# Attention, experts and MLP in one kernel: experts' rows laid out batch by batch, weight splits in 31 pieces

### What does this kernel compute?

```python
def _attn_ref(q, k, v):                      # q, k, v: (4, 8, 1152, 64)
    q_pool = q.reshape(B, H, S // 2, 2, D).mean(axis=3)
    scores = (1.0 / np.sqrt(D)) * np.matmul(q_pool, k.transpose(0, 1, 3, 2))
    attn = softmax(scores)                   # max subtracted, sum + 1e-9
    return np.matmul(attn, v)

def _moe_ref(x, w_gate, wq, wk, wv, wo):     # x: (4, 576, 512), 4 experts of width 64
    logits = x @ w_gate                      # the two largest of 4, softmax over them: w
    for e in range(E):
        q, k, v = x @ wq[e], x @ wk[e], x @ wv[e]
        a = causal_softmax(q @ k.transpose(0, 2, 1) / np.sqrt(64))
        ye = a @ v @ wo[e]
        out += (w of e, or 0 where e is not chosen) * ye
    return out

def _moe2_ref(x, U, V, w_ch1, w_ch2):        # rank 32; w_ch1 (512, 2048), w_ch2 (2048, 512)
    h = x.transpose(0, 2, 1) @ U @ V
    u = x + h.transpose(0, 2, 1)
    return u + np.maximum(u @ w_ch1, 0.0) @ w_ch2

# reference: attention, heads side by side as (4, 576, 512), then _moe_ref, then _moe2_ref
```

### What was edited?

The output of attention is laid out as `[P, batch, tile, columns]` instead of `[P, tile, all columns]`. The odd buffers are placed in a new order over it: w2 and its two parts within the first two batches, `u_odd` and the high features within the first three, the low features behind. SyncE loads w2 of step 1 ahead of the saves of the last batch but one; when those are saved it loads the second group's rows and w1 of step 2, and then comes the save of the last batch. ScalarE waits for all saves ahead of its first ReLU of step 1 instead of ahead of the whole step. The weights are split in 31 pieces from head 1 on: the two copies per expert become one, the subtractions are halved; heads 28 and 29 have two pieces.

```diff
--- before.py
+++ after.py
@@ -67,7 +67,8 @@
     EARLY = 4
     ON_POOL = range(KT - 2)
 
-    SPLIT_FROM = 4
+
+    SPLIT_FROM = 1
     LATE = (KT - 2, KT - 1)
     SUM_STEPS = 2
 
@@ -250,6 +251,13 @@
 
         @block.gpsimd
         def _(pool):
+            def splits_of(h):
+
+                n = h - SPLIT_FROM
+                if n <= ready.SPLITS - 5:
+                    return range(max(n, 0), n + 1)
+                return range(2 * n - 27, min(2 * n - 25, ready.SPLITS))
+
             def copy_k_hi(h):
                 u = h % 2
                 pool.wait_ge(turn_freed, keys_before["kc", h] + 1)
@@ -300,8 +308,8 @@
                 if h + 3 < HEADS:
                     pool_queries(pool, nc.gpsimd, h + 3)
                 add_tiles(h)
-                if SPLIT_FROM <= h < SPLIT_FROM + ready.SPLITS:
-                    ready.split(pool, h - SPLIT_FROM)
+                for n in splits_of(h):
+                    ready.split(pool, n)
             pool.wait_ge(ready.w_split, ready.SPLITS)
             ahead.constants(pool)
             add_tiles(HEADS - 1, LAST_ON_POOL)
@@ -692,18 +700,19 @@
                 dve.wait_ge(sums_picked, 2 * h + 2)
                 nc.vector.reciprocal(sum_inv[:, :], sum_inv[:, :]).then_inc(inverted, 1)
                 dve.wait_ge(inverted, h + 1)
-                cols = slice(h * D, (h + 1) * D)
+                cols = slice(h % H * D, (h % H + 1) * D)
+                x_rows = x_all[:, h // H, :, :]
                 src = turn[:, 0:3 * P].rearrange("p (t a d) -> p a t d", a=2, d=D)
                 by = sum_inv[:, 0:QT - 1].rearrange("p (a t) -> p a t", a=2)
                 nc.vector.tensor_tensor(
-                    x_all[:, 0:QT - 1, cols].rearrange("p (a t) d -> p a t d", a=2),
+                    x_rows[:, 0:QT - 1, cols].rearrange("p (a t) d -> p a t d", a=2),
                     src[:, :, 0:2, :], by.unsqueeze(3).to_broadcast([P, 2, 2, D]), ALU.mult
                     ).then_inc(x_full, 1)
-                nc.vector.tensor_tensor(x_all[0:LAST, QT - 1, cols], src[0:LAST, 1, 2, :],
+                nc.vector.tensor_tensor(x_rows[0:LAST, QT - 1, cols], src[0:LAST, 1, 2, :],
                                         sum_inv[0:LAST, QT - 1:QT].to_broadcast([LAST, D]),
                                         ALU.mult)
                 dve.wait_ge(x_full, h + 1)
-                nc.vector.tensor_tensor(x_all[0:SHIFT, 2, cols], src[0:SHIFT, 0, 2, :],
+                nc.vector.tensor_tensor(x_rows[0:SHIFT, 2, cols], src[0:SHIFT, 0, 2, :],
                                         sum_inv[0:SHIFT, 2:3].to_broadcast([SHIFT, D]),
                                         ALU.mult).then_inc(x_ready, 1)
 
@@ -844,35 +853,40 @@
 
             e, step = n // 4, n % 4
             raw, hi, lo = (w[:, :, e, :] for w in (self.wqk_raw, *self.wqk))
+            chunks = slice(0, 2) if step == 2 else slice(2, 4)
             if step == 0:
                 ins = ops.tensor_scalar(raw[:, :, 0:HD], raw[:, :, 0:HD], float(HD) ** -0.5,
                                         None, ALU.mult)
             elif step == 1:
-                ins = ops.tensor_copy(hi[:, :, HD:], raw[:, :, HD:])
-            elif step == 2:
-                ins = ops.tensor_copy(hi[:, :, 0:HD], raw[:, :, 0:HD])
+                ins = ops.tensor_copy(hi, raw)
             else:
-                ins = split_lo(ops, lo, raw, hi)
-        elif n < 4 * E + 8:
-
-            half, step = (n - 4 * E) // 4, (n - 4 * E) % 4
-            raw, hi, lo = (w[:, 2 * half:2 * half + 2, :] for w in (self.wvg_raw, *self.wvg))
-            out, out_hi, out_lo = (w[:, half, :] for w in (self.wo_raw, *self.wo_s))
+                ins = split_lo(ops, lo[:, chunks, :], raw[:, chunks, :], hi[:, chunks, :])
+        elif n < 4 * E + 12:
+
+            half, step = (n - 4 * E) // 6, (n - 4 * E) % 6
+            vg, out = (self.wvg_raw, *self.wvg), (self.wo_raw, *self.wo_s)
             if step == 0:
+                raw, hi, _ = (w[:, 2 * half:2 * half + 2, :] for w in vg)
                 ins = ops.tensor_copy(hi, raw)
             elif step == 1:
-                ins = ops.tensor_copy(out_hi, out)
-            elif step == 2:
+                raw, hi, _ = (w[:, half, :] for w in out)
+                ins = ops.tensor_copy(hi, raw)
+            elif step < 4:
+                raw, hi, lo = (w[:, 2 * half + step - 2, :] for w in vg)
                 ins = split_lo(ops, lo, raw, hi)
             else:
-                ins = split_lo(ops, out_lo, out, out_hi)
-        elif n == 4 * E + 8:
+                cols = slice((step - 4) * self.DM // 2, (step - 3) * self.DM // 2)
+                raw, hi, lo = (w[:, half, cols] for w in out)
+                ins = split_lo(ops, lo, raw, hi)
+        elif n == 4 * E + 12:
             ins = ops.tensor_copy(self.V4[0][:, :], self.V4_raw[:, :])
         else:
-            ins = split_lo(ops, self.V4[1][:, :], self.V4_raw[:, :], self.V4[0][:, :])
+            at = (n - 4 * E - 13) * (self.SQ // 2)
+            cols = slice(at, at + self.SQ // 2)
+            ins = split_lo(ops, self.V4[1][:, cols], self.V4_raw[:, cols], self.V4[0][:, cols])
         ins.then_inc(done, 1)
 
-    SPLITS = 26
+    SPLITS = 31
 
 
 class Programs:
...
@@ -1118,7 +1132,10 @@
             sp.dma_start(hidden.u[0][:, :, :], u_rows[0:hidden.TILES * P, :].rearrange(
                 "(t p) n -> p t n", p=P)).then_inc(hidden.u_loaded[0], 16)
             hidden.load_w1(sp, 1)
+            hidden.load_w2(sp, 1)
             save(batches - 2)
+            sp.wait_ge(u_saved, 16 * QT * (batches - 1))
+            hidden.steps.sync(sp, first=True)
             save(batches - 1)
             hidden.steps.sync(sp)
 
@@ -1144,7 +1161,7 @@
             pool.wait_ge(made, 7)
             nc.gpsimd.memset(vals[0][LAST:, QT - 1, :], 0.0).then_inc(zeroed, 1)
             nc.gpsimd.memset(U2[LAST:, QT - 1, :], 0.0).then_inc(zeroed, 1)
-            nc.gpsimd.memset(x_all[LAST:, QT - 1, :], 0.0).then_inc(zeroed, 1)
+            nc.gpsimd.memset(x_all[LAST:, :, QT - 1, :], 0.0).then_inc(zeroed, 1)
             pool.wait_ge(zeroed, 3)
 
         def gpsimd(pool, first=False):
...
@@ -1735,12 +1752,14 @@
             at, op = place(at, f"operand{n}", [P, KC // 2, self.W], F32R)
             self.ops.append(op)
 
-        at, u1 = place(at_x, "u_odd", [P, self.TILES, DM])
-        at, hid01 = place(at, "hid_hi_odd", [P, 2, T], F32R)
-        at, hid11 = place(at, "hid_lo_odd", [P, 2, T], F32R)
-        at, w2_raw1 = place(at, "w2_odd", [P, 2, DM])
+
+        at, w2_raw1 = place(at_x, "w2_odd", [P, 2, DM])
         at, w2_hi1 = place(at, "w2_hi_odd", [P, 2, DM], F32R)
-        self.end_x, w2_lo1 = place(at, "w2_lo_odd", [P, 2, DM], F32R)
+        end_two, w2_lo1 = place(at, "w2_lo_odd", [P, 2, DM], F32R)
+        at, u1 = place(end_two, "u_odd", [P, self.TILES, DM])
+        end_three, hid01 = place(at, "hid_hi_odd", [P, 2, T], F32R)
+        self.end_x, hid11 = place(end_three, "hid_lo_odd", [P, 2, T], F32R)
+        assert end_two <= at_x + 2 * batch_size and end_three <= at_x + 3 * batch_size
         self.u, self.w_hi, self.w_lo = (u0, u1), (hi0, hi1), (lo0, lo1)
         self.w2_raw, self.w2_hi, self.w2_lo = (w2_raw0, w2_raw1), (w2_hi0, w2_hi1), (w2_lo0, w2_lo1)
         self.hid = ((hid00, hid01), (hid10, hid11))
...
@@ -1935,14 +1954,15 @@
                 sp.dma_start(hidden.u[g % 2][:, :, :], src[g, :, :, :]
                              ).then_inc(hidden.u_loaded[g % 2], 16)
 
-            hidden.load_w1(sp, 2)
-            sp.wait_ge(u_saved, saves)
-            for n in range(1, STEPS):
+            if first:
+
+                load_u(1)
+                hidden.load_w1(sp, 2)
+                return
+            for n in range(2, STEPS):
                 if n > 2:
                     hidden.load_w1(sp, n)
                 hidden.load_w2(sp, n)
-                if n == 1:
-                    load_u(1)
                 g = n // PAIRS
                 if g > 0 and n % PAIRS == 2:
                     save(g - 1, (0, HALF))
@@ -2110,7 +2130,6 @@
 
             if first:
                 return first_step
-            act.wait_ge(u_saved, saves)
             for n in range(1, STEPS):
                 g, p = n // PAIRS, n % PAIRS
                 last = p == PAIRS - 1 and g + 1 < GROUPS
@@ -2123,6 +2142,8 @@
                 copy_first(n)
                 next_inputs(0)
                 next_inputs(1)
+                if n == 1:
+                    act.wait_ge(u_saved, saves)
                 hidden_hi(n, 0)
                 next_inputs(2)
                 hi_of_w1(n + 1, 0)
@@ -2234,13 +2255,13 @@
 
         with ExitStack() as until_mlp:
             at_x = nc.sbuf_base
-            x_all = until_mlp.enter_context(nc.sbuf_tensor("x_all", [P, QT, HEADS * D], F32))
+            x_all = until_mlp.enter_context(nc.sbuf_tensor("x_all", [P, B, QT, H * D], F32))
             x_ready = until_mlp.enter_context(nc.semaphore("x_ready"))
```

(14 more changed lines are left out.)

### What does the profiler show before the change?

One profiled execution on the slowest core, in us unless ns is written; L12 is line 12 of the kernel. 1 busy time (PEld: TensorE's weight loads), 2 busy tenths in 40 slices (PEclk: granted clock), 3 DMA queues, 4 the chain that ended last, 5 costly groups with the idle time before them and its releaser, 6 DMA issues. The chain is left out here.

```text
span 1176.6 us, 19898 instructions
## 1 busy us (share of the span) xinstructions
PE 1120.3 (95%) x7088; PEld 928.5 (79%) x7088; DVE 810.7 (69%) x1573; ACT 620.0 (53%) x1228; POOL 686.5 (58%) x689
## 2 busy tenths in 40 slices
PE   6999999999999999997899989779999999999998
PEld 5877778777777777786778777568888888888897
DVE  5788888888888888857556565655548754686554
ACT  4666666666666566546565656633334333443331
POOL 5888989989899899734333425422344333633330
PEclk9999999999999999999999999999999999999999
DMA  8211122222222121001001012132122512223121
GB/s 208 62 59 51 47 59 62 61 61 62 62 61 62 32 61 41 22 6 32 2 1 42 1 36 75 43 118 86 53 72 68 171 55 67 72 77 105 56 68 54
DMA packets 76593, 71.47 MB, mean 61 GB/s; under 512 B 11856, under 2 KB 54864, under 8 KB 76496
## 3 DMA queue, kind: packets, MB, share of 16 engines
q1 hardware_dynamic: 75888, 69.90, 19.9%
q10 hardware_dynamic: 608, 0.30, 0.1%
HBM read 60.74 MB, written 9.44 MB: 60 GB/s over the span
## 5 line engine op out<-in xcount | busy, mean ns | idle before, releaser
L645 DVE TENSOR_REDUCE part_max<-psA 128x1 f32<-128x384 f32 x465 | 250.4, 556 | 58.3 <-PE psA L380 35.5
L574 ACT ACTIVATE pT<-psA 128x576 f32<-128x576 f32 x288 | 187.6, 652 | 159.1 <-PE psA L399 150.4
L271 POOL TENSOR_TENSOR pT<-pT 128x576 f32<-128x576 f32 x157 | 222.6, 1418 | 25.7 <-ACT pT L574 3.6
L2156 DVE TENSOR_TENSOR hidden_parts<-psC,hidden_parts 128x384 f32<-128x384 f32 x168 | 91.0, 554 | 129.2 <-PE psC L2004 119.6
L380 PE MATMUL psA<-kT,qT 128*128 128x384 f32 x465 | 165.6, 378 | 5.2 <-DVE part_max L645 4.7
L413 PE MATMUL psA<-pT,v_raw 128*64 128x288 f32 x1152 | 153.8, 412 | 0.0
L1829 POOL TENSOR_TENSOR w_raw<-w_raw 128x256 f32<-128x256 f32 x24 | 17.7, 736 | 215.0 <-DMA w_raw<-in_moe_w_ch 214.8
L390 PE MATMUL psA<-qT,kT 128*128 128x288 f32 x576 | 132.4, 311 | 0.0
L399 PE MATMUL psA<-qTm,kT 128*128 128x288 f32 x576 | 123.2, 295 | 0.5 <-ACT qTm L560 0.5
L413 PEld LDWEIGHTS psA<-pT,v_raw 128*64 128x64 f32 x1152 | 76.9, 136 | 53.2 <-issue 6.3
L390 PEld LDWEIGHTS psA<-qT,kT 128*128 128x128 f32 x576 | 98.5, 189 | 18.4 <-issue 14.0
(11 more groups left out here) (197 smaller groups left out, 2632.4 us busy)
## 6 DMA issues: line engine op xcount, KB each, us to landing
w_raw<-in_moe_w_ch SPq DMA_DIRECT2D x48, 256.0 KB, 3.1
k_raw<-in_k SPq DMA_DIRECT2D x32, 288.0 KB, 3.1
v_raw<-in_v SPq DMA_DIRECT2D x32, 288.0 KB, 2.8
q_raw<-in_q SPq DMA_DIRECT2D x31, 256.0 KB, 3.3
w_even<-in_moe_w_ch SPq DMA_DIRECT2D x12, 512.0 KB, 5.0
w_odd<-in_moe_w_ch SPq DMA_DIRECT2D x12, 512.0 KB, 4.9
u_rows<-x_all SPq DMA_DIRECT2D x16, 256.0 KB, 2.0
u_even<-u_rows SPq DMA_DIRECT2D x2, 1536.0 KB, 6.8
```

The lines of the kernel that those rows point to most:

```text
L271: nc.gpsimd.tensor_tensor(pT[:, KT, :], pT[:, KT, :], pT[:, j, :], ALU.add).then_inc(part_summed, 1)
L574: nc.scalar.activation(pT[:, j, :].rearrange("p (a c) -> p a c", a=2), scores[n % 2][:, :, 0:HALF], ACT.Exp, scale=0.5 * float(D) ** -0.5) ...
L645: nc.vector.tensor_reduce(part_max[u][:, t, c:c + 1], maxes[n % 2][:, 0:PIECE], AX.X, ALU.max).then_inc(max_freed[n % 2], 1)
L2156: nc.vector.tensor_tensor(to, session((k, n))[:, 0:W], other, ALU.add).then_inc(added, 1)
```

### How fast was the old version?

| | |
|---|---|
| Median of 3 runs | 1180.08 us (1177.22 to 1180.35) |
| The profiled execution's own time | 1178.35 us |
| Its span in the profile | 1176.6 us, mean granted clock 0.992 |
| PE (matmul) busy | 1120.3 us, 95% |
| PEld (weight load) busy | 928.5 us, 79% |
| DVE busy | 810.7 us, 69% |
| POOL busy | 686.5 us, 58% |
| ACT busy | 620.0 us, 53% |

### What was expected?

TensorE was taken to set the pace before and after, so only its idle and slow time could be won. The sum was 1180 - 6 (seam) - 2 (attention) = 1172 us, 8 times in 10 between 1167.5 and 1177.0.

### Faster or slower?

Faster: a run takes 1.0% less time than it did.

| | before | after |
|---|---|---|
| Median of 5 runs | 1180.35 us (1177.22 to 1181.82) | 1168.82 us (1166.03 to 1169.94) |
| Ratio of the times | | 0.9898 (95% interval 0.9884 to 0.9911) |
| Span in the profile | 1176.6 us | 1166.5 us |
| PE busy | 1120.3 us | 1118.7 us |
| DVE busy | 810.7 us | 807.6 us |

The account below looks back on a forecast made before the run.

Parts of the forecast that it names:

- The seam between experts and MLP: Between experts and feature mixing: loading w2 under the last batch removes TensorE's 4.5 us pause and 1.5 us behind it, 6.0 us.
- The estimate of 1.5 us for the low clock: Behind the seam's pause: some 3.9 us run at a lower clock, four matmuls taking 1.30 us for 0.87 us; loss 1.5 us.
- Attention: In attention: halved pieces, one per head, give back about half of TensorE's 4.7 us of waits for VectorE, 2 us.
- VectorE waits for its partial sums: In attention: VectorE waits for nearly full GpSimd's partial sums before reducing the next maxima; TensorE waits 10 times, 4.7 us.
- The rival for a slower time: Early loads delay saves, so the seam's pause stays; overfilled GpSimd costs about 1 us in five heads: 1185 us; slower 0.04.

### Why was the prediction right, and where it was not?

**The outcome.** I had forecast 1172.0 us with a range of 1167.5 to 1177.0 us; the kernel took 1168.82 us, 1.0% less than before. The main cause is that TensorE, which sets the pace, lost two kinds of stall: a pause between the experts and the MLP with a stretch at a low clock behind it (6.5 us in the traces), and most of the excess time of eight of the nine long heads in attention (5.2 us in the traces). With each part made alone the medians were 7.3 us and 5.3 us below the kernel before. That the total stayed in the range is in part luck: the sum of 8 us had one term right (6.0 us), one at less than half (2 us), and left out a stretch that took 1.6 us longer.

**The seam between experts and MLP: right, in mechanism and size.** I had argued that ScalarE, held by the late load of w2, keeps TensorE idle for 4.5 us, and that a low clock costs 1.5 us more behind it. The traces of before and after differ by 6.5 us from the first save of the last batch to the end. Over all profiles, this stretch took 395.1 to 396.1 us in the three kernels with every load late and 388.6 to 390.8 us in the six with every load early. When w2 alone was loaded late again, a pause of 3.43 us came back and the kernel took 1174.06 us. When ScalarE's wait alone was put back, it took 1168.37 us, as fast as the whole change. So it was the load, not the wait. The estimate of 1.5 us for the low clock was loosely worked out: four matmuls in 1.30 us where they take 0.87 us, over 3.9 us, make 1.3 us. The low clock was inferred from matmul durations; the granted clock confirms it. These are the windows of the kernel before (us, then busy us and count for PE, PEld, DVE, ACT, POOL, then the granted clock, DMA share and GB/s):

```profile
785.00:790.00 5.00, 3.60 (x16) 2.86 (x16) 0.70 (x2) 0.00 (x0) 0.00 (x0) 1.00 0.86 250
790.00:795.00 5.00, 1.76 (x7) 1.77 (x8) 0.56 (x1) 1.44 (x2) 4.54 (x5) 0.87 1.00 357
795.00:800.00 5.00, 5.00 (x21) 4.32 (x20) 2.54 (x4) 1.26 (x2) 0.72 (x1) 0.79 0.30 117
```

The clock column reads 0.87 and 0.79: (0.13 + 0.21) x 5 us = 1.7 us of full-speed time missing. In the changed kernel the same stretches read 1.00.

**Attention: right that the long pieces cost time, wrong in why, and too small.** I had said that GpSimd is nearly full (it was busy for 89% of the time from 30 to 510 us), that VectorE waits for its partial sums, and that halving the pieces gives back half of TensorE's 4.7 us of waits, 2 us. It gave back 5.2 us. A long piece is a GpSimd subtraction of 512 columns or more, which makes the low part of a weight in the background. The step that failed is "VectorE waits for its partial sums": the list of waits has no wait of VectorE for GpSimd anywhere in attention, before or after. VectorE's own instructions were longer. At the end of each head VectorE adds probability tiles in two instructions with both inputs in SBUF. In head 23 of the kernel before, VectorE:

```profile
390.91 1.89 DVE L666 SCALAR_TENSOR_TENSOR p_sum<-pT 128x576 f32<-128x576 f32 x1 [0.59 <-ACT pT L574]
392.90 2.00 DVE L671 TENSOR_TENSOR p_sum<-p_sum,pT 128x576 f32<-128x576 f32 x1
```

and GpSimd:

```profile
390.90 1.28 POOL L44 TENSOR_TENSOR wo_lo<-wo_raw,wo_hi 128x512 fp32r<-128x512 f32 x1
392.87 1.41 POOL L238 TENSOR_TENSOR k_parts<-k_raw,k_parts 128x576 fp32r<-128x576 f32 x1 [0.69 <-ACT k_parts L528]
```

The two engines start together, and each of VectorE's sums takes the GpSimd instruction's time plus most of its own (0.76 us when alone). This head took 17.20 us, where a head without a long piece takes 15.31 us. A head with one long wqk piece took 15.89 us, its second sum 1.64 us. In the changed kernel head 23 has a cast in this place (1.15 us), and VectorE's timeline reads:

```profile
388.41 0.97 DVE L674 SCALAR_TENSOR_TENSOR p_sum<-pT 128x576 f32<-128x576 f32 x1 [0.57 <-ACT pT L582]
389.49 0.98 DVE L679 TENSOR_TENSOR p_sum<-p_sum,pT 128x576 f32<-128x576 f32 x1
```

In most heads a half subtraction still costs 0.35 us of VectorE's time (1.10 or 1.11 us for the second sum), but VectorE has that much slack: the heads stay at 15.3 to 15.4 us. The exceptions are head 15 with 15.6 us, where the first sum took 1.24 us too, and head 29.

How much a long piece costs hangs on which engine starts first, by hundredths of a microsecond. In head 23 of the kernel that had only the layout and the seam new, with the same long piece, VectorE started first, and the head took 15.7 us and not 17.2 us:

```profile
391.46 0.76 DVE L667 SCALAR_TENSOR_TENSOR p_sum<-pT 128x576 f32<-128x576 f32 x1 [0.57 <-ACT pT L575]
```

```profile
391.48 1.88 POOL L44 TENSOR_TENSOR wo_lo<-wo_raw,wo_hi 128x512 fp32r<-128x512 f32 x1
```

Above, GpSimd started at 390.90 us and VectorE at 390.91 us. So up to 1.5 us of the 5.2 us may be a chance of the profiled execution of the kernel before; with the split pieces alone the median, over several executions, was 5.3 us lower all the same. That VectorE is held up by GpSimd's reads, and not by GpSimd being late, was shown by adding an instruction of 1024 columns to eight heads of the changed kernel: a copy within SBUF (1.57 us) made attention 4.8 us longer, a memset (0.96 us), which reads nothing, 0.3 us. The Trainium skill says the same on its page "SBUF — State Buffer", section "Who interferes with whom": a VectorE instruction with two SBUF inputs contends with a GpSimd instruction that reads SBUF, not with one that only writes it, and the later one is blocked. The traces agree: VectorE's second sum took 1.40 us with the copy and 0.76 us with the memset, and in head 23 the engine that started later was the one held up.

**Why 2 us was too small.** TensorE's listed waits for the maxima were 4.7 us and the prediction took half. All but 0.6 us of them went, and attention gained 1.1 us beyond these 4.1 us that no wait of the list accounts for. The list does not hold all of the loss: with the added copy attention grew by 4.8 us and these listed waits only from 0.6 us to 1.0 us. As I read it, nearly all went because length acts as a threshold and not in proportion: a piece that fits into VectorE's slack costs the head next to nothing. The opposite test agrees. With the eight half subtractions made whole again, the count and heads unchanged, attention grew by 9.8 us, of which some hangs on the same order of starting. The old 26 long pieces moved three heads earlier changed nothing (ratio 0.9992, 0.9978 to 1.0005).

**What was given back.** The stretch from head 30 to the first save of the last batch is 1.6 us longer after the change. The prediction had no such term. The windows of this stretch before,

```profile
500.00:540.00 40.00, 36.93 (x280) 31.39 (x280) 26.59 (x68) 20.52 (x50) 15.47 (x33) 1.00 0.10 27
540.00:580.00 40.00, 33.92 (x248) 29.46 (x247) 22.38 (x62) 23.76 (x66) 14.86 (x36) 0.94 0.01 1
580.00:620.00 40.00, 37.66 (x257) 29.94 (x258) 22.60 (x61) 25.47 (x69) 15.05 (x34) 0.97 0.00 1
```

and after:

```profile
500.00:540.00 40.00, 35.47 (x260) 30.90 (x258) 25.00 (x70) 20.41 (x51) 13.02 (x28) 0.96 0.09 27
540.00:580.00 40.00, 35.71 (x254) 31.46 (x253) 20.96 (x61) 23.43 (x66) 14.72 (x35) 0.91 0.01 1
580.00:620.00 40.00, 37.65 (x267) 29.44 (x266) 24.37 (x63) 25.50 (x69) 14.48 (x33) 1.00 0.00 1
```

The missing clock is (0.06 + 0.03) x 40 = 3.6 us before and (0.04 + 0.09) x 40 = 5.2 us after, which is the 1.6 us. In eleven profiles of kernels with the same work there, this stretch took 270.7 to 276.1 us, without regard to layout or pieces. Taking off half of the time that each spent at the lower of the two clock levels (1.2 in place of 2.4 GHz) leaves 265.7 to 267.3 us, and 266.8 us before against 266.7 us after. So the clock accounts for the 1.6 us. Why it falls more often in one kernel than in another, in the thin work at the change from attention to the experts, stays open; I take it for chance.

**The rival for a slower time** had the early loads delay the saves beyond the first ReLU, and the new pieces overfill GpSimd in heads 1 to 3, 28 and 29. The first ReLU didn't wait for the saves. Heads 1 to 3 took 15.31 to 15.36 us, within 0.07 us of before; only head 29, with two subtractions back to back, was long, and so it was before (15.79 us against 15.74 us).

### What carries over to other kernels?

When background work shares a core with a critical chain, ask what each of its instructions reads and how long it is, not only whether its engine has time: here GpSimd had time for a memset in eight heads at next to no cost, while subtractions from SBUF beside VectorE's sums cost TensorE 0.4 to 1.9 us a head until they were halved to fit VectorE's slack. A wait list can't show this, because the blocked engine appears busy; compare the shortest and the longest duration of one instruction. And where such a cost hangs on which engine starts first, one profile is a poor measure of it. Where a load sits behind a wait for a buffer, place the buffer over the part of the old data that is finished first; and in a queue worked in order, mind what stands ahead of the load that is needed first.

### What did the runs show of the hardware?

- A GpSimd subtraction of 512 columns took 1.28 us when it came first and 1.79 us when VectorE's sum was under way, and its half 0.72 us or 1.25 us: each engine holds the other up, and the one that starts later is the longer. A start 0.01 us earlier or 0.02 us later decided between a head of 17.2 us and one of 15.7 us.
- One VectorE instruction of 128x576 with two SBUF inputs took 0.76 us alone, or when it started first, and up to 2.02 us when GpSimd's instruction had started first. A GpSimd memset of 1024 columns beside it took 0.94 to 0.96 us and did not lengthen it.
- Pauses of TensorE of 4.48 and 4.45 us were followed by granted clocks of 0.87 and 0.79 (in two stretches of 5 us) in one kernel and 0.66 (in one) in the other, about 1.7 us of full-speed time each; after a pause of 3.43 us at the same place the clock stayed at 1.00.
